# Layer 2 of a dense mixture as seven block products over pairs of steps, with weight sums kept in DRAM

### Which function is being tuned?

```python
# first mixture: N, D, E, F = 2304, 512, 8, 1024
for e in range(E):
    h = np.maximum(x @ w1[e], 0.0)      # layer 1: 2304x512 by 512x1024
    ye = h @ w2[e]                      # layer 2: 2304x1024 by 1024x512
    out += P[:, e:e + 1] * ye
```

### What was edited?

In superblocks 2 and 3 layer 2 is computed for a pair of steps at once (512 hidden columns) by Strassen's products in Winograd's form. The hidden blocks of the two token halves and the two steps form a 2x2 block matrix, and so do the weights of layer 2 (the two steps by the two halves of D). Seven products of sums of blocks take the place of eight. One product is 3 token tiles, each of two hidden blocks by three matmuls of 256 columns: 18 matmuls, 126 for a pair, where the plain form has 72 of 512 columns. A period of a pair has seven slots; in each slot TensorE does two of the fourteen layer 1 products of the pair (12 matmuls of 384 columns) and then one layer 2 product of the pair before (`back`). `collect` adds one half of a bank (256 columns) of each of three tiles into `acc` after each product, 21 a pair. VectorE makes four hidden sums of 768 columns a pair. The products whose results are used twice go on in the same half of PSUM.

The sums of w1 (made in superblock 1 as before) and four blocks of sums of w2 (new, `w2_sums`) are written to DRAM in superblock 1, two transfers of 512 KB a step. In superblocks 2 and 3 GpSimd makes no weight sums; instead each slot loads one bundle of 128x1024 (two blocks of layer 1, one of layer 2) into one of three stages, ScalarE makes its high part and GpSimd its low part. The last pair's layer 2 is done after the last layer 1, with pieces of the second mixture between its products, and the last six tiles are routed behind it in another order.

```diff
--- before.py
+++ after.py
-FIRST = (2, 4, 6, 9, 11, 13)
-CHOOSE = (7, 14)
 PEEL = 4
+NH = NQ // 2
+SLOTS = 7
+UNIT = ((((0, 1), (0, 5))), ((0, 6), (0, 2)), ((0, 7), (0, 3)), ((0, 4), (1, 1)), ((1, 5), (1, 6)), ((1, 2), (1, 7)),
+        ((1, 3), (1, 4)))
+OPERAND = {1: 0, 6: 1, 5: 2, 2: 3, 7: 4, 3: 5, 4: 6}
+BUFS = (0, 1, 2, 3, 0, 1, 2)
+BUFS0 = (0, 1, 2, 0, 1, 2, 3)
+STAGES = (0, 1, 2, 0, 1, 2, 1)
+OPS = (0, 1, 2, 0, 1, 2, 1)
+GOES = ((1, 1, 1), (1, 1, 0), (0, 0, 1), (1, 0, 0), (1, 0, 1), (0, 0, 0), (0, 1, 0))
+FRESH = (0, 2, 3, 6)
+RAW2 = {0: (0, 1), 1: (1, 1), 4: (0, 0)}
+SUM2 = {2: 1, 3: 2, 5: 0, 6: 3}
+TILE1, TILE2, TILE3 = 1, 4, 6
...
+            def keep_w1_sums(e, q):
+
+                k = step_no(0, e, q)
+                sp.wait_ge(s_sum, 4 * k + 4)
+                sp.dma_start(sums1[e, q].rearrange("i p f -> p i f"),
+                             w1_source(k)[1][:, :, :, :].rearrange("p i a f -> p i (a f)")).then_inc(s_ss, 16)
+
+            def keep_w2_sums(e, q):
+
+                sp.wait_ge(s_tt, 3 * (step_no(0, e, q) + 1))
+                sp.dma_start(sums2[e, q // 2].rearrange("i p r f -> r p i f")[q % 2], Tw[:, :, :]).then_inc(s_ts, 16)
...
+            def load_stage(sb, e, h, s):
+
+                n = pair_no(sb, e, h)
+                if fixed(n, 0) and s < 3:
+                    if s == 0:
+                        sp.wait_ge(s_ss, 16 * KS)
+                    sp.wait_ge(*((s_w1l, 3 * KS), (s_w1l, 3 * KS - 1), (s_tt, 3 * KS))[s])
+                elif s < 3:
+                    sp.wait_ge(s_bl, SLOTS * (n - 1) + (3, 6, 5)[s] + 1)
+                else:
+                    sp.wait_ge(s_bl, SLOTS * n + (0, 1, 2, 4)[s - 3] + 1)
+                dst = stage[STAGES[s]]
+                if not fixed(n, LAST):
+                    for at, (u, i) in enumerate(UNIT[s]):
+                        q = 2 * h + u
+                        part = dst[:, at * NK * P:(at + 1) * NK * P]
+                        if i in (1, 2, 4):
+                            a, f = (0, 1, 1)[(1, 2, 4).index(i)], slice(P, 2 * P) if i == 4 else slice(0, P)
+                            sp.dma_start(part.rearrange("p (a f) -> p a f", a=NK), w1v[e, q][:, a::2, f]).then_inc(s_stage[STAGES[s]], 16)
+                        else:
+                            sp.dma_start(part, sums1[e, q, (5, 6, 7, 3).index(i)]).then_inc(s_stage[STAGES[s]], 16)
+                earlier = pair_before(sb, e, h)
+                if earlier:
+                    _, pe, ph = earlier
+                    part = dst[:, D:2 * D].rearrange("p (r f) -> p r f", r=2)
+                    if s in RAW2:
+                        a, d = RAW2[s]
+                        sp.dma_start(part, w2p[pe, ph, a][:, :, d * D // 2:(d + 1) * D // 2]).then_inc(s_stage[STAGES[s]], 16)
                     else:
-                        sp.dma_start(w1raw[:, :, :], w1v[1:E][e, 0]).then_inc(s_w1raw, 16)
+                        sp.dma_start(part, sums2[pe, ph, SUM2[s]]).then_inc(s_stage[STAGES[s]], 16)
...
+            def w2_sums(k):
+
+                w = w2raw[:, :, :].rearrange("p m (h f) -> p (m h) f", h=2)
+                if not fixed(k, 0):
+                    pool.wait_ge(s_ts, 16 * k)
+                nc.gpsimd.tensor_tensor(Tw[:, 0:2, :], w[:, 0::2, :], w[:, 2:4, :], ALU.subtract).then_inc(s_tt, 1)
+                pool.wait_ge(s_tt, 3 * k + 1)
+                nc.gpsimd.tensor_tensor(Tw[:, 2, :], Tw[:, 1, :], w[:, 0, :], ALU.subtract).then_inc(s_tt, 1)
+                pool.wait_ge(s_tt, 3 * k + 2)
+                nc.gpsimd.tensor_tensor(Tw[:, 3, :], w[:, 1, :], Tw[:, 2, :], ALU.add).then_inc(s_tt, 1)
+
+            def bundle_lo(n, s):
+
+                i, cols = buf(n, s), columns(n)
+                pool.wait_ge(s_bh, SLOTS * n + s + 1)
+                nc.gpsimd.tensor_tensor(BL[i][:, cols], stage[STAGES[s]][:, cols], BH[i][:, cols].bitcast(F32),
+                                        ALU.subtract).then_inc(s_bl, 1)
+
+            def op_lo(m, i):
+
+                src = (SU, SV, SU, SV)[i - 2]
+                pool.wait_ge(s_ophi, SLOTS * m + i + 1)
+                nc.gpsimd.tensor_tensor(OL[OPS[i]][:, :, :], src[:, :, :], OH[OPS[i]][:, :, :].bitcast(F32),
+                                        ALU.subtract).then_inc(s_olp, 1)
...
+            def bundle_hi(n, s):
+
+                if fixed(n, 0):
+                    ready = ((s_p4, KS - 1), (s_l2, TS * (KS - 1)), (s_p4, KS), (s_q[5], 1), (s_q[2], 1), (s_q[3], 1),
+                             (s_l2, TS * KS))[s]
+                elif s > 3:
+                    ready = s_m, 21 * (n - 1) + 3 * (s - 4) + 3
+                elif fixed(n, 1):
+                    ready = (s_q[(1, 6, 7, 4)[s]], 2)
+                else:
+                    ready = s_m, 21 * (n - 2) + 3 * (3 if s == 3 else s + 4) + 3
+                cols = columns(n)
+                act.wait_ge(s_stage[STAGES[s]], staged(n, s))
+                act.wait_ge(*ready)
+                nc.scalar.activation(BH[buf(n, s)][:, cols], stage[STAGES[s]][:, cols], ACT.Copy).then_inc(s_bh, 1)
...
+            def op_hi(m, h, i):
+
+                part = slice(h, h + 2)
+                source = (V12[:, part, :], V22[:, part, :], SU[:, :, :], SV[:, :, :], SU[:, :, :], SV[:, :, :],
+                          V11[:, part, :])[i]
+                if i in (0, 1, 6):
+                    act.wait_ge({0: s_v12, 1: s_v22, 6: s_v11}[i], 2 * (m + 1))
+                else:
+                    act.wait_ge(s_s, 4 * m + i - 1)
+                if i > 2:
+                    act.wait_ge(s_m, 21 * m + 3 * (i - 3 if i < 6 else 4) + 3)
+                elif fixed(m, 0):
+                    act.wait_ge(s_l2, TS * KS)
+                else:
+                    act.wait_ge(s_m, 21 * (m - 1) + (12, 21, 18)[i])
+                nc.scalar.activation(OH[OPS[i]][:, :, :], source, ACT.Relu if i in (0, 1, 6) else ACT.Copy).then_inc(s_ophi, 1)
...
+            def hidden_sum(m, h, i):
+
+                part = slice(h, h + 2)
+                if i == 2:
+                    dve.wait_ge(s_v21, 2 * (m + 1))
+                    dve.wait_ge(s_v11, 2 * (m + 1))
+                    dve.wait_ge(s_v22, 2 * (m + 1))
+                    dve.wait_ge(s_v12, 2 * (m + 1))
+                    if not fixed(m, 0):
+                        dve.wait_ge(s_olp, 4 * m - 1)
+                    out, raw, other, op = SU, V11, V21[:, part, :], ALU.add
+                if i == 3:
+                    dve.wait_ge(s_s, 4 * m + 1)
+                    if not fixed(m, 0):
+                        dve.wait_ge(s_olp, 4 * m)
+                    out, raw, other, op = SV, V22, SU[:, :, :], ALU.subtract
+                if i == 4:
+                    dve.wait_ge(s_s, 4 * m + 2)
+                    dve.wait_ge(s_olp, 4 * m + 1)
+                    out, raw, other, op = SU, V12, SV[:, :, :], ALU.add
+                if i == 5:
+                    dve.wait_ge(s_s, 4 * m + 3)
+                    dve.wait_ge(s_olp, 4 * m + 2)
+                    out, raw, other, op = SV, V22, V21[:, part, :], ALU.subtract
+                nc.vector.scalar_tensor_tensor(out[:, :, :], raw[:, part, :], 0.0, other, ALU.max, op).then_inc(s_s, 1)
+
+            def op_lo(m, h, i):
+
+                src = {0: V12, 1: V22, 6: V11}[i]
+                dve.wait_ge(s_ophi, SLOTS * m + i + 1)
+                nc.vector.scalar_tensor_tensor(OL[OPS[i]][:, :, :], src[:, h:h + 2, :], 0.0,
+                                               OH[OPS[i]][:, :, :].bitcast(F32), ALU.max, ALU.subtract).then_inc(s_olv, 1)
+
+            def collect(sb, e, h, i):
+
+                m = pair_no(sb, e, h)
+                half, right, low = GOES[i]
+                if not fixed(m, 0) or i > 0:
+                    dve.wait_ge(s_ev, 21 * m + 3 * i)
+                for j in range(TPB):
+                    t = half * TPB + j
+                    tile = accs[sb][:, t, right * D // 2:(right + 1) * D // 2]
+                    weight = Pw[:, sb * TS + t, bass.ds(e, 1)]
+                    psum = bank[L2B[j]][:, low * D // 2:(low + 1) * D // 2]
+                    dve.wait_ge(s_m, 21 * m + 3 * i + j + 1)
+                    if fixed(e, 0) and h == 0 and i in FRESH:
+                        ins = nc.vector.tensor_scalar(tile, psum, weight, None, ALU.mult)
+                    else:
+                        ins = nc.vector.scalar_tensor_tensor(tile, psum, weight, tile, ALU.mult, ALU.add)
+                    ins.then_inc(s_ev, 1)
...
+            def unit(sb, n, s, at, u, i, new):
+
+                k = 2 * n + u
+                w, x = buf(n, s), OPERAND[i]
+                ready = {1: (s_v11, k), 5: (s_v12, k), 2: (s_v21, k), 6: (s_r1, k + 1), 7: (s_c2, k + 1),
+                         3: (s_r5, k + 1), 4: (s_v22, k + 1)}[i]
+                if fixed(k, 0) and i in (1, 5, 2):
+                    ready = {1: (s_hlo, 4 * KS - 3), 5: (s_c12, KS), 2: (s_c21, KS)}[i]
+                pe.wait_ge(*ready)
+                if new and u == 0:
```

(169 more changed lines are left out.)

593 lines of the change are left out of this document (379 added, 214 removed).

### What did one profiled run look like?

The page is one execution under the profiler, slowest core; times in us unless marked ns, Lnnn a source line. Parts: engine busy times, 40 slices in busy tenths (PEclk is TensorE's granted clock), DMA queues, the critical chain, the costliest instruction groups (busy, mean ns, idle before and its releaser), DMA issues. The chain is left out here.

```text
span 1894.3 us, 30597 instructions
## 1 busy us (share of the span) xinstructions
PE 1873.1 (99%) x10814; PEld 1680.8 (89%) x10814; DVE 1205.8 (64%) x2201; ACT 650.2 (34%) x1135; POOL 1089.1 (57%) x910
## 2 busy tenths in 40 slices
PE   8999999999999999999999999999999999999997
PEld 7789989999999999999999999999999999888997
DVE  3886665555667777776556677877656565533533
ACT  3443343333334333333333433333333333323221
POOL 5866666666678657666667876766766663111111
PEclk8999999999999999999999999999999999999999
DMA  8724444454444222222212122221233222412752
GB/s 231 202 67 151 157 159 152 150 170 160 152 157 145 67 67 84 67 84 67 66 66 67 67 78 67 85 75 59 90 101 106 96 69 106 151 37 84 258 174 67
DMA packets 124548, 211.37 MB, mean 112 GB/s; under 512 B 9054, under 2 KB 58974, under 8 KB 124448
## 3 DMA queue, kind: packets, MB, share of 16 engines
q1 hardware_dynamic: 119408, 194.52, 31.5%
q0 software_dynamic: 5040, 15.51, 2.4%
HBM read 161.86 MB, written 49.19 MB: 111 GB/s over the span
## 5 line engine op out<-in xcount | busy, mean ns | idle before, releaser
L1262 DVE SCALAR_TENSOR_TENSOR acc<-bank,Pw,acc 128x512 f32<-128x512 f32 x516 | 386.0, 751 | 233.7 <-PE bank L1582 222.1
L1582 PE MATMUL bank<-W2H,HL 128*128 128x512 f32 x1152 | 450.1, 391 | 0.0
L1581 PE MATMUL bank<-W2L,HH 128*128 128x512 f32 x1152 | 450.0, 391 | 0.0
L1580 PE MATMUL bank<-W2H,HH 128*128 128x512 f32 x1152 | 449.3, 390 | 0.5 <-DVE acc L1256 0.5
L595 POOL TENSOR_TENSOR W1L<-w1raw,W1H 128x512 fp32r<-128x512 f32 (+1 forms) x190 | 191.7, 1031 | 327.1 <-ACT W1H L763 327.1
L1557 PE MATMUL bank<-XHa,W1H 128*128 128x384 f32 x960 | 321.2, 335 | 0.4 <-DVE c L1235 0.2
L1561 PE MATMUL bank<-XHa,W1L 128*128 128x384 f32 x960 | 320.8, 334 | 0.0
L1559 PE MATMUL bank<-XLa,W1H 128*128 128x384 f32 x960 | 320.7, 334 | 0.0
L786 ACT ACTIVATE HH<-c 128x384 fp32r<-128x384 f32 x288 | 150.6, 526 | 488.6 <-PE bank L1582 324.2
L1582 PEld LDWEIGHTS bank<-W2H,HL 128*128 128x128 f32 x1152 | 216.2, 188 | 45.3
L1580 PEld LDWEIGHTS bank<-W2H,HH 128*128 128x128 f32 x1152 | 216.4, 188 | 43.1 <-DVE acc L1256 0.7
(11 more groups left out here) (212 smaller groups left out, 2892.1 us busy)
## 6 DMA issues: line engine op xcount, KB each, us to landing
w1raw<-in_moe_w SPq DMA_DIRECT2D x96, 512.0 KB, 4.3
w2raw<-in_moe_w SPq DMA_DIRECT2D x96, 512.0 KB, 3.4
sorted_rows<-blank SPq DMA_DIRECT2D x147, 257.0 KB, 3.6
Wa<-in_moe_w SPq DMA_DIRECT2D x7, 2048.0 KB, 8.2
Wb<-in_moe_w SPq DMA_DIRECT2D x7, 2048.0 KB, 9.7
QK<-qk SPq DMA_DIRECT2D x20, 384.0 KB, 5.0
KV<-kv SPq DMA_DIRECT2D x20, 384.0 KB, 6.6
nxt<-sorted_rows POOLq DMA_DIRECT2D x23, 257.0 KB, 3.0
```

Of the source, the lines that this page charges most:

```text
L1262: ins = nc.vector.scalar_tensor_tensor(tile, psum, weight, tile, ALU.mult, ALU.add)
L1580: mm(dst, HH[:, h, tok], W2H[s][:, m, :], start=(m == 0), stop=False)
L1581: mm(dst, HH[:, h, tok], W2L[s][:, m, :], start=False, stop=False)
L1582: last = mm(dst, HL[:, h, tok], W2H[s][:, m, :], start=False, stop=(m == 1))
```

### How long did it take before?

| | before |
|---|---|
| device time, median of 3 (lowest to highest) | 1895.62 us (1892.58 to 1895.84) |
| the profiled execution: span | 1894.3 us |
| busy PE, its weight loads (PEld), DVE, ACT, POOL | 1873.1, 1680.8, 1205.8, 650.2, 1089.1 us |
| mean granted TensorE clock | 0.996 of full speed |
| first mixture, superblocks 2 and 3 | about 600 to 1597 us of the span |
| DMA traffic, share of the 16 engines from 120 to 560 us, from 560 to 1590 us | 46%, 24% |

### Did it help?

New time over old: 1.0922, so slower.

The changed kernel takes 2069.34 us (median of 4, 2065.98 to 2070.83), the kernel before 1895.59 us: ratio 1.0922, 95% interval 1.0906 to 1.0937. The prediction was 1864 us, faster. It is 174 us slower instead.

A forecast was written before the change was run, and what follows sets the result against it. TensorE's own matmuls were taken as the bound: layer 2 saves 1.20 us a pair, 38 us over 32 pairs, less 7 us for the ends, giving 1864 us, 8 times in 10 between 1848 and 1894 us.

The forecast's parts named there:

- the other engines stay below the new period: Superblocks 2 and 3: every engine but TensorE needs less than about 29.8 us a pair; GpSimd 24.8 us.
- hidden behind the next layer 1 products: VectorE's collects, half the size of those at 0.751 us, fit while TensorE does the next layer 1 products, about 2.1 us.
- GpSimd gets about 3 us more a step, still under 15.5: Superblock 1: GpSimd's added work is about 3 us a step and its total stays under 15.5 us.
- The ends: Filling the first pair, and the last pair without layer 1 between its products: 7 us taken off the gain.
- TensorE's own matmuls bound these stages before: Superblock 2 before the change: TensorE is busy for all 400 us of a stretch, so its matmuls set the pace.
- one of 256 columns takes 0.1205 us: Layer 2: a 256-column matmul takes 0.1205 us, from 0.418 ns a column and about 0.0135 us beside them.
- loading weights does not limit it: Layer 2: full weight loads follow one another at 0.112 us, not quite the limit at 256 columns.
- the gain of 1.2 us a pair: A pair's layer 2 goes from 16.38 to 15.18 us: 1.20 us a pair, 38 us over 32 pairs.
- The other side: Case for a slower kernel: GpSimd's slots, with a late stage or unhidden loads, add 1.8 us a pair; about 1915 us; slower 0.17.
- a late stage: Part of the slower case: a stage comes late, besides GpSimd's overfull slots; no size of its own given.
- Its first half: Part of the slower case: GpSimd needs 4.4 us in each of slots 1 to 4, which are 4.26 us long.

### Why was the prediction wrong?

The kernel became 174 us slower (2069.3 against 1895.6 us), where 1864 us, 32 us faster, had been predicted.

**The main cause, of superblocks 2 and 3, was a wait that the forecast did not have: VectorE and GpSimd exclude each other.** The step that failed was that the other engines stay below the new period. The forecast counted GpSimd's busy time by itself (24.8 us of a pair of 29.8 us), gave VectorE's sums and low parts no price, and took its collects (the additions of layer 2's results into `acc`) as hidden behind the next layer 1 products. But the new form gives VectorE seven operations of 768 columns a pair with both inputs in SBUF, and gives GpSimd eleven long subtractions. An operation of VectorE that takes 0.95 us alone took 2.04 us on average when GpSimd was at work beside it all the time, as it waited for the instruction in progress. Its collects then came late, and TensorE, which may not touch a half bank before its collect, stood still: 44 waits for collects, 55.4 us. With one input of these operations taken from PSUM in experts 4 to 6, and nothing else changed, they took 0.95 us, TensorE was busy for all of the six pairs looked at, and a pair took 29.7 to 30.0 us instead of 32.3 to 32.7. With the operations cut to 8 columns throughout, the first mixture ended 96.5 us earlier. That is the larger part of the 150 us by which these superblocks missed their forecast (119 us longer instead of 31 shorter).

Seen from TensorE, the loss in these superblocks is of two kinds. It stood idle for 103 us (0.2 us before the change). And for 101 us the granted clock was at the lower of its two levels (1.2 instead of 2.4 GHz); in the same superblocks of the kernel before it was never there. TensorE worked for 86 of these 101 us, at about half its pace, so that the clock cost about 43 us by an estimate. Together that is 146 of the 150 us. Timeline of PE of the changed kernel, before and after a wait:

```profile
831.52 0.28 PE L2213 MATMUL bank<-BH,OL 128*128 128x256 f32 x1
836.70 0.66 PE L2183 MATMUL bank<-XHb,BH 128*128 128x384 f32 x1 [4.90 <-DVE V L1675]
837.16 0.52 PE L2185 MATMUL bank<-XLb,BH 128*128 128x384 f32 x1
837.48 0.52 PE L2186 MATMUL bank<-XHb,BL 128*128 128x384 f32 x1
```

After 4.9 us idle the matmuls follow one another at 0.32 us instead of 0.174; the granted clock from 836 to 840 us was 0.50.

**The second cause, of superblock 1, was a step taken too lightly: "GpSimd gets about 3 us more a step, still under 15.5".** The work did fit (GpSimd is busy for 406 us of 551), and it was not the cost. The queue of loads is served in order; in two of four steps the load of the next w1 stood behind the wait for the new sums of w2 (3.5 us of GpSimd, made behind two low parts of 2.4 us), and GpSimd then waited up to 7.5 us for w1. With the load put ahead of that wait, superblock 1 fell from 551 to 497 us (496 before the change) and the kernel from 2069.3 to 2019.3 us, with all the added work and transfers in place.

**The ends were put too low, and the pairs beside the routing were not priced.** With both causes removed (w1 loaded first, VectorE's seven operations cut to 8 columns) the kernel took 1911.9 us, still 0.9% slower than before (interval 0.6 to 1.1%), though the second mixture happened to have one tile fewer. Seven us had been taken off for the first and the last pair. The first alone took 35.8 us, where its own matmuls need 23. From the start of the last pair to the second mixture's first outputs it took 15 us more than before, of which about 6 are matmuls (layer 2 has 252 of 256 columns there, 30.1 us, where the plain form had 108 of 512, 24.6 us). That is 13 and 9 us by this estimate, 22 instead of 7. The 30 pairs between took 935 us, and the same 60 steps before the change 933 us, so the gain was gone there too: the pairs beside the routing took up to 37.8 us instead of 29.6. Which of VectorE's small chains costs how much there was not tested.

**What was right.** That TensorE's own matmuls bound these stages before; that one of 256 columns takes 0.1205 us (measured 0.119) and that loading weights does not limit it; and with it the gain of 1.2 us a pair: an undisturbed pair took 29.6 us against 31.0 for two steps before, 1.4 us less. The other side had also been named, GpSimd's 4.4 us in slots of 4.26 us and a late stage, at 1915 us. Its first half points to the right engine, but gives neither the mechanism nor the size. The late stages (the buffers of weights loaded from DRAM) are at most a small cause: with the loads cut to an eighth, the pairs of experts 4 to 6 went from 32.5 only to 31.7 us, and with the PSUM operand TensorE did not wait although ScalarE waited for the stages almost as long as before (26.6 us in six pairs against 28.6).

**What could have been read before.** In the kernel before, `HL<-c,HH` (two SBUF inputs) took 709 ns on average between 1000 and 1100 us, and `HL<-bank,HH`, as long but with one input in PSUM, 548 ns. Over the whole kernel the longest of the first form took 1564 ns, of the second 557:

```profile
L1240 DVE SCALAR_TENSOR_TENSOR HL<-c,HH 128x384 fp32r<-128x384 f32 x19 | 13.4, 709 | 0.6
...
L1240 DVE SCALAR_TENSOR_TENSOR HL<-bank,HH 128x384 fp32r<-128x384 f32 x7 | 3.8, 548 | 0.0
```

There the wait was harmless, as TensorE had a whole step before it needed the result. The Trainium skill's "SBUF — State Buffer", section "SBUF: two separate sides", says which instructions meet: one of VectorE with two SBUF inputs and one of GpSimd that reads SBUF. These two rows agree with it.

### What carries over to other kernels?

Where VectorE and GpSimd both work on SBUF, cost each of VectorE's operations with two SBUF inputs as its own time plus what is left of GpSimd's instruction (here 0.95 us became 2.0 on average), and ask what stands behind it in VectorE's queue; a sum of busy times under the period proves nothing once the next matmul waits for a collect of the slot before. When a wait is added to a queue that is served in order, list what stands behind it: here a load of w1 that was itself unchanged cost 54 us.

### What did the runs show of the hardware?

- The wait of VectorE does not always end with the GpSimd instruction in progress. Timelines of the changed kernel:

```profile
828.97 7.12 DVE L1710 SCALAR_TENSOR_TENSOR SU<-V,SV 128x768 f32<-128x768 f32 x1 [0.88 <-POOL OL L794]
```

```profile
828.82 2.40 POOL L787 TENSOR_TENSOR BL<-stage,BH 128x1024 fp32r<-128x1024 f32 x1
831.16 1.81 POOL L794 TENSOR_TENSOR OL<-SV,OH 128x768 fp32r<-128x768 f32 x1
832.93 2.33 POOL L787 TENSOR_TENSOR BL<-stage,BH 128x1024 fp32r<-128x1024 f32 x1
```

  Three instructions of GpSimd, none of them lengthened, went by before VectorE's, which ended 0.83 us after the third: 7.12 us for an operation of 0.95. It cost TensorE the 4.9 us idle between 831.8 and 836.7 us. Elsewhere the two took turns: from 1207 to 1217 us each of VectorE's sums took about 3 us and each low part of GpSimd behind it 2.58 us. So it does not hold here that the one that comes second waits for one instruction only. What decides between the two was not tested.
- Matmuls with split float32 operands take 0.119 us with 256 columns and 0.174 us with 384, each with its own load of 128x128 weights; with the 0.2275 us of one of 512 columns this is 0.42 ns a column and about 0.012 us beside them.
